# Down products of the second layer's last two tiles in seven products of halves, with their weight factors made during its first tile

## The edit

In the second and the third tile of the second layer (`k` from 16) the down product of a step is made with seven products of halves as well. A step's activated block has four quarters and its down weights have four blocks of 128x256. Four of the products (`live`) use three quarters and one sum of quarters and are made between the up products of the next step. The other three (`deferred`) use sums of quarters that are kept in memory of the core for all eight steps, and are made at the end of the tile. Each product is nine matmuls of 128x256. VectorE makes four sums of quarters a step (`pair_sum`), the low parts (`live_low`, and `late_low` for two steps at once), and at the end of a tile adds the parts of the output up (`join`). The negative side of the leaky activation moves to ScalarE (`below`) from `k = 17` on; in the first tile and at `k = 16` both steps of it are VectorE's.

The weight factors of the down product are made once, in `k` 9 to 15 of the first tile, in 64 steps of 128x256, 32 subtractions and 32 low parts (`down_step`) with 32 high parts on ScalarE (`down_high`), and stored to device memory; they are loaded from there through a ring of 14 slots in the last two tiles, 256 KB for each of the 56 products of a tile. The order of VectorE's and ScalarE's work in the first tile changes with it.

```diff
+    HALF = DM // 2
+    LIVE, LATE, RING = 4, 3, 14
+    NV = NW - 2
+    K_V = 2 * PER
...
+    def by_act(k):
+        return k > K_V
+
+    STEPS = 8 * PER
+    FIRST_STEPS, NEXT_STEPS = 5, 4
+
+    def steps(k, group):
+
+        if not PER < k < K_V:
+            return range(0)
+        at = (FIRST_STEPS + NEXT_STEPS) * (k - PER - 1)
+        cut = (at, at + FIRST_STEPS, at + FIRST_STEPS + NEXT_STEPS)
+        if k == K_V - 1:
+            cut = (at, at + FIRST_STEPS + 1, STEPS)
+        return range(cut[group], cut[group + 1])
+
...
+            def live(k, i):
...
+                for u in range(3):
+                    for m, (gi, wi) in enumerate(((0, 0), (0, 1), (1, 0))):
+                        mm = pe.matmul(unit(i, u), parts[q % 8][:, gi, u * 128:(u + 1) * 128],
+                                       w_ring[q % RING][:, HALF * wi:HALF * (wi + 1)],
+                                       start=(c == 0 and opens(i, u) and m == 0), stop=(c == PER - 1 and m == 2),
+                                       skip_group_check=True)
+                mm.then_inc(f_used, 1)
...
+            def deferred(v, d, c):
...
+                for u in range(3):
+                    for m, (gi, wi) in enumerate(((0, 0), (0, 1), (1, 0))):
+                        mm = pe.matmul(unit((0, 2, 0)[d], u), parts[q % 8][:, gi, u * 128:(u + 1) * 128],
+                                       w_ring[q % RING][:, HALF * wi:HALF * (wi + 1)],
+                                       start=False, stop=(c == PER - 1 and m == 2), skip_group_check=True)
+                mm.then_inc(f_used, 1)
...
-            for k in range(1, NK):
+            for k in range(1, K_V + 1):
                 multiply(k, 0)
                 multiply(k, 1)
                 for n in range(NOB):
                     gathers(k - 1, n)
                     if n + 2 < 7:
                         multiply(k, n + 2)
-            for n in range(NOB):
-                gather(NK - 1, n)
+            for k in range(K_V + 1, NK):
+                tile, c = divmod(k - K_V, PER)
+                if c == 0:
+                    multiply(k, 0)
+                    multiply(k, 1)
+                    deferred(tile - 1, 1, 2)
+                    deferred(tile - 1, 1, 3)
+                    multiply(k, 2)
+                    multiply(k, 3)
+                    deferred(tile - 1, 1, 4)
+                    deferred(tile - 1, 1, 5)
+                    multiply(k, 4)
+                    deferred(tile - 1, 1, 6)
+                    multiply(k, 5)
+                    multiply(k, 6)
+                    deferred(tile - 1, 1, 7)
+                else:
+                    multiply(k, 0)
+                    multiply(k, 1)
+                    live(k - 1, 0)
+                    multiply(k, 2)
+                    multiply(k, 3)
+                    live(k - 1, 1)
+                    multiply(k, 4)
+                    live(k - 1, 2)
+                    multiply(k, 5)
+                    multiply(k, 6)
+                    if c == PER - 1:
+                        live(k, 0)
+                    live(k - 1, 3)
+                if c == PER - 1:
+                    for i in range(1, LIVE):
+                        live(k, i)
+                    for n in range(PER):
+                        deferred(tile, 0, n)
+                    deferred(tile, 1, 0)
+                    deferred(tile, 1, 1)
+                    for n in range(PER):
+                        deferred(tile, 2, n)
+            for n in range(2, PER):
+                deferred(NV - 1, 1, n)
...
+            def below(k, n):
+
...
+                act.activation(at, of, ACT.Relu, scale=-1.0).then_inc(h_under, 1)
+                act.wait_ge(h_under, 4 * sum(map(by_act, range(PER, k))) + PLACE[n] + 1)
+                act.activation(at, at, ACT.Copy, scale=alpha[:, f:f + 1]).then_inc(h_below, 1)
...
+            def down_high(g):
+
+                m, at = divmod(g, 8)
+                if at in (0, 1, 3, 6):
...
+                    act.activation(down_part[j][:, 0:HALF].bitcast(F32R), down_sum[j == 1], ACT.Copy).then_inc(down_hi, 1)
...
+                if not by_act(k):
+                    dve.wait_ge(h_active, 4 * k + PLACE[n])
+                    dve.tensor_scalar(at, of, 0.0, alpha[:, f:f + 1], ALU.min, ALU.mult).then_inc(h_below, 1)
                 dve.wait_ge(h_below, 4 * p + PLACE[n] + 1)
-                dve.scalar_tensor_tensor(out=hidden(k, n), in0=of, scalar=0.0, in1=below,
-                                         op0=ALU.max, op1=ALU.add).then_inc(h_active, 1)
+                dve.scalar_tensor_tensor(out=hidden(k, n), in0=of, scalar=0.0, in1=at, op0=ALU.max,
+                                         op1=ALU.subtract if by_act(k) else ALU.add).then_inc(h_active, 1)
+
...
+            def pair_sum(k, n):
+
+                p, c = k - K_V, (k - K_V) % PER
+                a11, a21, a22, a12 = quarters
...
+                    dve.tensor_tensor(s1, a21, a22, ALU.add).then_inc(s_sums, 1)
...
+                    dve.tensor_tensor(late[2][c], a11, a21, ALU.subtract).then_inc(s_sums, 1)
...
+                    dve.tensor_tensor(late[0][c], s1, a11, ALU.subtract).then_inc(s_sums, 1)
...
+                    dve.tensor_tensor(late[1][c], a12, late[0][c], ALU.subtract).then_inc(s_sums, 1)
...
+            def live_low(k, i):
...
+                dve.tensor_tensor(parts[q % 8][:, 1], live_factor(i), parts[q % 8][:, 0].bitcast(F32),
+                                  ALU.subtract).then_inc(f_ready, 1)
+
+            def late_low(v, d, c):
+                q = turn(v, LIVE + d, c)
+                both = parts_two[q % 8 // 2]
+                dve.wait_ge(f_hi, event(q))
+                dve.tensor_tensor(both[:, 1], late_two[d][c], both[:, 0].bitcast(F32),
+                                  ALU.subtract).then_inc(f_ready, 1)
...
+            def join(v, n, wide, of, i):
...
+                dve.tensor_tensor(total[n][:, wide], of, total[n][:, wide], ALU.add).then_inc(joined, 1)
...
+            def down_step(g):
+
+                m, at = divmod(g, 8)
+                b11, b12, b21, b22 = (down_block(m, r, h) for r in range(2) for h in range(2))
+                t, u = down_sum
+                if at in (0, 1, 3, 6):
+                    to, of, less = {0: (t, b12, b11), 1: (u, b22, b12), 3: (t, b22, t), 6: (t, b21, t)}[at]
...
+                    dve.tensor_tensor(to, of, less, ALU.subtract).then_inc(down_made, 1)
+                else:
+                    j = {2: 0, 4: 1, 5: 2, 7: 3}[at]
+                    dve.wait_ge(down_hi, 4 * m + j + 1)
+                    dve.tensor_tensor(down_part[j][:, HALF:2 * HALF].bitcast(F32R), down_sum[j == 1],
...
-            for k in range(PER, NK):
-                w, c = divmod(k, PER)
-                last, new = w < NW - 1 and c == PER - 1, c == 0
+            for k in range(PER, K_V):
+                c = k - PER
+                last, new = c == PER - 1, c == 0
                 chain_sum(k, 0)
                 leak(k, 0)
                 if last:
-                    factor_low(w + 1, 0)
-                    factor_low(w + 1, 1)
+                    factor_low(2, 0)
+                    factor_low(2, 1)
                 if new:
-                    factor_low(w, 4)
+                    factor_low(1, 4)
                 quarter_low(k, 0)
+                for n in range(2):
+                    split_low(NP + 2 * c + n)
+                for step in steps(k, 0):
+                    down_step(step)
                 if last:
-                    factor_sum(w + 1, 3)
-                    factor_low(w + 1, 2)
+                    factor_sum(2, 3)
+                    factor_low(2, 2)
+                    factor_low(2, 3)
                 if new:
-                    factor_low(w, 5)
-                    factor_low(w, 6)
-                if last:
-                    factor_low(w + 1, 3)
-                if w < NW - 1 and 4 <= c < 7:
-                    factor_sum(w + 1, c - 4)
+                    factor_low(1, 5)
+                    factor_low(1, 6)
+                if 4 <= c < 7:
+                    factor_sum(2, c - 4)
                 chain_sum(k, 2)
                 leak(k, 2)
+                quarter_low(k, 2)
                 leak(k, 1)
-                quarter_low(k, 2)
                 chain_sum(k, 3)
                 quarter_low(k, 1)
-                if w == 1:
-                    for n in range(2):
-                        split_low(NP + 2 * c + n)
+                for step in steps(k, 1):
+                    down_step(step)
                 leak(k, 3)
                 quarter_low(k, 3)
-            for n in range(1, NOB, 2):
-                rows_copied(n)
+            for k in range(K_V, NK):
+                v, c = divmod(k - K_V, PER)
+                chain_sum(k, 0)
+                if k == K_V:
+                    factor_low(2, 4)
+                if c:
+                    leak(k - 1, 3)
+                    live_low(k - 1, 2)
```

(130 more changed lines are left out.)

378 lines of the change are left out of this document (337 added, 41 removed).

## The computation

```python
def reference(...):                      # q, k, v: (4, 8, 576, 64); all float32
    # windowed attention: softmax(q k^T / 8) over 0 <= i - j < 64, times v
    x = attn_out.transpose(0, 2, 1, 3).reshape(2304, 512)
    # first layer, d_ff = 2048
    h = x @ w_in_a;  r = max(h, 0);  x2 = (s * r * r + b) @ w_out_a
    # second layer, d_ff = 2048
    h = x2 @ w_in_b
    g = max(h, 0) + alpha * min(h, 0)
    return g @ w_out_b                   # (2304, 512)
```

## Baseline

| | |
|---|---|
| median of 3 runs | 843.31 us (843.09 to 843.37) |
| the profiled execution, its span | 843.27 us, 841.4 us |
| PE busy, PEld busy | 835.1 us (99%), 774.1 us (92%) |
| DVE busy, ACT busy | 531.7 us (63%), 363.2 us (43%) |
| chain that ended last | PE 98%, DMA 1%, DVE 1% |
| DMA | 148.58 MB, mean 177 GB/s; slices of 21 us reach 301 GB/s |
| granted TensorE clock | 1.00, and 9 in each of the 40 slices |
| second layer's `gather` (L779) | first matmul at 472.3 us, last at 837.9 us |
| `factor_low`, 128x768 on DVE (L1402) | mean 952 ns |
| `split_low` of a down weight, 128x512 on DVE (L1270) | mean 685 ns |

### Profiler output for the unedited kernel

How to read it: one execution, slowest core, us unless ns; L and a number is a source line. 1 busy time by engine, 2 the same in 40 slices (tenths; PEclk the granted TensorE clock), 3 DMA queues, 4 the chain that set the end, 5 groups by cost and what they waited for, 6 DMA issues and landing times.

```text
span 841.4 us, 14787 instructions
## 1 busy us (share of the span) xinstructions
PE 835.1 (99%) x5462; PEld 774.1 (92%) x5462; DVE 531.7 (63%) x1286; ACT 363.2 (43%) x889; POOL 14.7 (2%) x30
## 2 busy tenths in 40 slices
PE   8999999999999999999999999999999999999998
PEld 7999999999999999999999998888898898898887
DVE  7776676667667376667678565668554566554543
ACT  7666565565565344444445432235322234221221
POOL 6000000000000000000000000000000000000000
PEclk9999999999999999999999999999999999999999
DMA  6844368876454632787867765454654344644402
GB/s 233 266 159 146 113 207 301 287 229 219 157 170 139 222 118 76 270 267 272 267 213 244 245 199 157 143 142 123 225 157 119 113 125 113 191 122 115 121 4 76
DMA packets 81464, 148.58 MB, mean 177 GB/s; under 512 B 8432, under 2 KB 25584, under 8 KB 81392
## 3 DMA queue, kind: packets, MB, share of 16 engines
q1 hardware_dynamic: 81392, 147.63, 54.4%
HBM read 107.23 MB, written 40.37 MB: 175 GB/s over the span
## 4 chain that ended last, share of the span: by engine, by line
PE 98%; DMA 1%; DVE 1%; issue 0%; POOL 0%; SPq 0%; DVEq 0%; ACT 0%
PE hid L728 27%; PE hid L660 16%; PE acc L690 16%; PE acc L779 16%; PE acc L754 5%; PE bank_x L779 4%; PE bank_y L779 4%; PE bank_x L809 2%; PE bank_x L800 2%; PE bank_y L758 1%; PE bank_x L758 1%; PE bank_x L864 1%; PE bank_y L864 1%; DMA plain_mem<-in_qk 1%; PE bank_x L728 0%; PE bank_y L728 0%
## 5 line engine op out<-in xcount | busy, mean ns | idle before, releaser
L728 PE MATMUL hid<-split_mem 128*128 128x384 f32 x1302 | 256.2, 335 | 0.0
L728 PEld LDWEIGHTS hid<-split_mem 128*128 128x128 f32 x1302 | 228.3, 188 | 14.3
L779 PE MATMUL acc<-w_out,split_mem 128*128 128x512 f32 x576 | 148.3, 393 | 0.0
L660 PE MATMUL hid<-split_mem 128*128 128x384 f32 (+2 forms) x780 | 147.2, 337 | 0.0
L690 PE MATMUL acc<-split_mem,w_out 128*128 128x384 f32 x768 | 145.1, 337 | 0.0
L1061 ACT ACTIVATE split_mem<-plain_mem 128x384 fp32r<-128x384 f32 x128 | 67.3, 526 | 159.7 <-DVE plain_mem L1470 158.6
L660 PEld LDWEIGHTS hid<-split_mem 128*128 128x128 f32 x780 | 133.3, 188 | 2.5 <-issue 2.4
L690 PEld LDWEIGHTS acc<-split_mem,w_out 128*128 128x128 f32 x768 | 133.1, 188 | 1.2 <-issue 0.2
L779 PEld LDWEIGHTS acc<-w_out,split_mem 128*128 128x128 f32 x576 | 106.7, 188 | 16.9
L1453 DVE TENSOR_TENSOR plain_mem<-hid,plain_mem 128x384 f32<-128x384 f32 x72 | 40.1, 557 | 118.1 <-ACT plain_mem L1044 68.9
L1483 DVE TENSOR_TENSOR split_mem<-plain_mem,split_mem 128x384 fp32r<-128x384 f32 x128 | 70.8, 553 | 34.6 <-ACT split_mem L1061 34.2
(11 more groups left out here) (134 smaller groups left out, 891.0 us busy)
## 6 DMA issues: line engine op xcount, KB each, us to landing
split_mem<-factors_scratch SPq DMA_DIRECT2D x224, 256.0 KB, 2.9
factors_scratch<-plain_mem SPq DMA_DIRECT2D x88, 256.0 KB, 2.9
plain_mem<-in_qk SPq DMA_DIRECT2D x15, 640.0 KB, 5.7
plain_mem<-in_v SPq DMA_DIRECT2D x18, 512.0 KB, 4.1
plain_mem<-in_w_in_a SPq DMA_DIRECT2D x24, 256.0 KB, 3.2
factors_scratch<-split_mem SPq DMA_DIRECT2D x24, 256.0 KB, 3.4
plain_mem<-x_scratch SPq DMA_DIRECT2D x8, 768.0 KB, 5.5
out<-plain_mem SPq DMA_DIRECT2D x17, 256.0 KB, 3.5
```

Of the source, the lines that this page charges most:

```text
L660: mm = pe.matmul(hid[f % 2][:, at], w_in[:, f, wi, dc, :], x[t % 2][:, xi, dc, at], start=(dc == 0 and n == 0), stop=(dc == ND - 1 and n = ...
L728: mm = pe.matmul(product_bank(k, n)[:, 0:TILE], ring[k % 2][:, n, wi, cc * 128:(cc + 1) * 128], xc[n][:, xi, cc * TILE:(cc + 1) * TILE], s ...
L779: mm = pe.matmul(rows_bank[a][:, :], gq[k % 2][j][:, gi, a * 128:(a + 1) * 128], w_out[:, wi, 2 * c + j, :], start=(c == 0 and j == 0 and ...
```

## Measured

About level: a run takes 0.27% more time than it did.

The changed kernel takes 845.41 us (median of 7 runs, 843.89 to 846.61); the kernel before takes 843.09 us beside it (842.81 to 843.72). The ratio is 1.0027, with a 95% interval of 1.0015 to 1.0039: slower by 0.27%. The profiled execution took 843.89 us, its span is 842.0 us (before: 843.27 and 841.4 us). It is the fastest of the seven, so the trace explains 0.6 us of difference; the other 1.5 us up to the median are not read from any trace.

What follows compares the result with a forecast made beforehand. The prediction took TensorE to bound the kernel where the change acts: 843.3 - 15.7 + 3 + 1 + 3 + 0.7 = 835.3, rounded up to 836.0 us for the factor loads, range 830.0 to 842.0.

Steps and rivals of the forecast that it cites:

- TensorE's work: Second layer's down products: 63 matmuls of 128x256 replace 36 of 128x512, 1.0 us less a step, 15.7 us over 16 steps.
- waits in the new tiles: Steps with four live products, 11.5 us each: VectorE's operations run in chains with ScalarE, 1 us given to waits.
- the ends of two tiles: Last quarters pass through VectorE and ScalarE before their products: some 1.5 us a tile, 3 us for two.
- The end of the kernel: The last join and store, put at 0.7 us.
- Ordinary steps hold that: First tile, all steps but the last: VectorE's added 3.8 us a step fits, so no waits were charged.
- the last step of the first tile: VectorE, already busy 13.45 of 16 us, overflows with the added factor work: 3 us lost once.
- The rival that was named: Each short step waits over 1 us for VectorE, ScalarE or a factor load: 844 to 846 us; slower had chance 0.10.
- The factor loads: Loads of weight factors, wanting about 250 GB/s; for them the forecast was rounded up from 835.3 to 836.

## Afterwards

### Why the prediction was wrong

**The main cause of the outcome.** The new tiles gave what was foreseen, about 12 us, and the making of the weight factors in the first tile took 12.4 us back, because VectorE and ScalarE did it in their queues ahead of the sums and copies for which TensorE's two product banks wait. With 56 of the 64 factor steps left out and every transfer kept, the kernel took 833.4 us instead of 845.4; with all of them on the idle GpSimd, nothing left out, 834.4 us. In the first six of the steps with factor work it is the place in the queues: they lost 6.0 us, and 1.0 us with the same work in another order (839.0 us). In the last step of the tile and the one after it, which lost 6.3 us, place and amount of work were not told apart.

**Right in kind, mis-sized: TensorE's work.** It was said that 63 matmuls of 128x256 in place of 36 of 128x512 save 1.0 us a step, since weight loads of 188 ns overlap. They start 0.118 us apart in the live products (nine in 1.06 us), and 0.120 apart in the deferred ones (78 from 692.81 to 702.17 us). By the start-to-start times the 36 of a step had taken 6 x 1.39 = 8.34 us, and the 63 take 36 x 0.118 + 27 x 0.120 = 7.49 us: 0.85 us a step, 13.6 us over 16 steps where 15.7 were forecast. The term was mis-sized by 2.1 us, mainly through 0.116 for 0.118 to 0.120.

**Right, with a smaller size: waits in the new tiles.** 1 us was set down for waits in the short steps; there are none in the steps shown (11.57 us from step to step, 11.5 forecast) and 0.2 us in the whole list. 3 us were set down for the ends of two tiles. The last two tiles take 228.9 us (609.3 to 838.2) where they took 240.9 (597.4 to 838.3), 12.0 us less; what is left between that and 13.6 is 1.6 us. It is a remainder, not read from waits. The end of the kernel, with its join, was given 0.7 us: from the last matmul to the end of the span it is 3.8 us (838.2 to 842.0) instead of 3.1 (838.3 to 841.4).

**Wrong: the step "Ordinary steps hold that", which put nothing for waits there and cost 6.0 us.** The forecast added up VectorE's time in the first tile, 3.8 us more in a step of 15.6 us, found that it fits, and charged 3 us once for the last step, where it does not. The addition was right: the 64 steps kept VectorE busy for 26.3 us, with a mean of 0.42 us for one. In the ordinary steps (9 to 14 of the layer's numbering, 476 to 572 us) VectorE is busy 74.0 of 96 us, against 58.6 before, so it has 22 us to spare; and TensorE still loses time in all six but the first (99.9 us for 93.8). What was not asked is what stands in front of what. One such step, in the timeline of the changed kernel:

```profile
527.56 0.42 DVE L1965 TENSOR_TENSOR plain_mem<-plain_mem 128x256 f32<-128x256 f32 x1
528.01 0.42 ACT L1373 ACTIVATE plain_mem<-plain_mem 128x256 fp32r<-128x256 f32 x1 [1.09 <-DVE plain_mem L1965]
...
528.93 0.43 DVE L1965 TENSOR_TENSOR plain_mem<-plain_mem 128x256 f32<-128x256 f32 x1
529.39 0.42 ACT L1373 ACTIVATE plain_mem<-plain_mem 128x256 fp32r<-128x256 f32 x1 [0.95 <-DVE plain_mem L1965]
529.71 0.47 ACT L1302 ACTIVATE plain_mem<-hid 128x384 f32<-128x384 f32 x1
...
530.33 1.28 PE L910 MATMUL hid<-split_mem 128*128 128x384 f32 x6 [0.76 <-ACT plain_mem L1302]
```

ScalarE is idle for about 1 us twice, waiting for the next difference of weight blocks from VectorE (L1965) to make its high part (L1373), while the up product that it is to copy (L1302) has been ready since 528.2 us. TensorE's next product of that bank (L910) waits for the copy. The chain begins further back: VectorE's first difference stands behind the low part of a down weight, whose high part on ScalarE had waited 0.99 us for its load. ScalarE is busy for only 34.5 of the 96 us; it waits at the head of its queue. A second order of the same operations on the same engines took 839.0 us, 6.4 us less, with VectorE as busy as ever (75.4 of 96 us); in these six steps it lost 1.0 us where the change lost 6.0. The Trainium skill says the same in general, on the page "PSUM — Partial Sum Buffer", section "Engine vs sequencer instructions": the queues of ScalarE, VectorE and GpSimd are strictly first in, first out. This trace agrees: the copy, ready at 528.2 us, starts at 529.71 behind two high parts.

**Wrong in size: the last step of the first tile.** It was to overflow and cost 3 us. The last step and the one after it (steps 15 and 16) take 37.6 us instead of 31.3, 6.3 us more, with one wait of 3.67 us. It is again for ScalarE's copy: the product is ready at 579.5 us, and the copy starts at 583.95, behind high parts that wait for VectorE's differences and two high parts of the next tile. That wait costs more than itself: the granted clock is 0.58 on average in the 4.1 us behind it, between its two levels of 1.2 and 2.4 GHz:

```profile
580.00:584.50 4.50, 0.89 (x4) 0.38 (x2) 3.87 (x8) 3.01 (x6) 0.00 (x0) 1.00 0.49 175
584.50:588.60 4.10, 4.04 (x12) 3.62 (x13) 3.40 (x7) 0.52 (x1) 0.00 (x0) 0.58 0.23 59
```

Six up matmuls and six down matmuls behind the wait take 4.07 us (584.56 to 588.63) where they take 2.43 otherwise, 1.6 us lost. How much of these steps' loss is VectorE's amount of work (10 factor steps beside the next tile's four low parts and a sum) and how much its order stays open. Two other orders still lost 4.8 and 5.9 us here. With the last 8 factor steps on GpSimd and the splits of the down weights moved ahead of a sum they lost 5.7 us (839.2 us in all). With no factor work on VectorE and ScalarE at all the two steps lose 1.6 us.

**The rival that was named.** It was said that the time would end at 844 to 846 us if each short step of the new tiles waited over 1 us for VectorE, ScalarE or a load. The time is there, the mechanism is not: the new tiles have no such waits. The agreement in the number is luck, and the rival's sum was wrong as well: 843.3 - 15.7 + 16.8 (14 waits of 1.2 us) + 6.7 (the other costs) is 851.1 us, and only without the 6.7 is it 844.4.

**The sum as measured, by the profiled executions.** 841.4 - 13.6 (matmuls) + 1.6 (what is left in the last two tiles) + 12.4 (first tile) + 0.7 (end) - 0.5 (the first tile's earlier start, 471.8 against 472.3 us) = 842.0 us, the span. The forecast had 3 us where the 12.4 stand.

**Transfers.** The kernel moves 192.7 MB instead of 148.6. Storing 7 factors of 56 instead of all took 3.4 us off the changed kernel but only 0.9 us off the one without factor work. They lengthen waits that the queues have made; alone they cost little. The factor loads, for which the forecast was rounded up by 0.7 us, cost no wait.

### What to carry to other kernels

A sum of busy times says whether work fits on an engine and nothing about whether it fits at that place in its queue: for each operation that frees a buffer for the bottleneck engine, list what stands ahead of it on its own engine, and what those operations wait for in turn, one engine or one load further back. Work that nobody waits for soon belongs behind the operations with a deadline, and a chain of small steps that goes to and fro between two engines should not stand ahead of one; here it did best on an engine with an empty queue, though each step took about twice as long (GpSimd's 128x256 subtractions show 0.85 to 0.97 us, rough as its spans are, VectorE's 0.42, and the kernel was 11 us faster). A change that frees time in one stage should be costed with the stage that prepares for it.

### What the runs showed of the hardware

GpSimd slows VectorE, and not all of its operations alike. VectorE's groups at 470 to 595 us, first of the changed kernel, then of the one with all factor work on GpSimd:

```profile
L1982 DVE TENSOR_TENSOR split_mem<-plain_mem,split_mem 128x384 fp32r<-128x384 f32 x29 | 16.2, 557 | 13.9 <-ACT split_mem L1386 13.4
L1849 DVE TENSOR_TENSOR plain_mem<-hid,plain_mem 128x384 f32<-128x384 f32 x22 | 12.2, 555 | 3.9 <-PE hid L910 2.8 <-ACT plain_mem L1302 0.9
L1878 DVE TENSOR_SCALAR plain_mem<-plain_mem,consts 128x384 f32<-128x384 f32 x21 | 8.8, 419 | 0.5
```

```profile
L1975 DVE TENSOR_TENSOR split_mem<-plain_mem,split_mem 128x384 fp32r<-128x384 f32 x29 | 19.3, 664 | 13.8 <-ACT split_mem L1404 13.4
L1863 DVE TENSOR_TENSOR plain_mem<-hid,plain_mem 128x384 f32<-128x384 f32 x23 | 12.7, 553 | 9.8 <-PE hid L938 6.2 <-ACT plain_mem L1330 3.0 <-issue 0.5
L1892 DVE TENSOR_SCALAR plain_mem<-plain_mem,consts 128x384 f32<-128x384 f32 x23 | 12.9, 560 | 0.5
```

An operation with both inputs in SBUF (L1982, L1975) goes from 557 to 664 ns; the same with one input in PSUM (`hid`) stays at 555 and 553. The Trainium skill, page "SBUF — State Buffer", section "SBUF: two separate sides", states that the two engines share a pair of SBUF ports as an exclusive lock, and that it concerns VectorE's operations with two SBUF inputs, against GpSimd operations that read SBUF, and VectorE's operations in a mode that uses both ports. These two rows agree with the first of the two cases. The third, with one tensor and a scalar from SBUF, goes from 419 to 560 ns as well, while the same operation on a tensor in PSUM stays at 611 and 609; whether it runs in such a mode no row here tells. VectorE's factor steps had taken 26.3 us there (13.3 + 13.0), and its busy time fell from 74.0 to 67.1 of 96 us (476 to 572 us) all the same.

Matmuls of 128x256 with a weight load each run at 0.118 to 0.120 us from start to start, 78 in a row without a gap, although each weight load shows about 0.19 us: by the profile's records neighbouring loads overlap not only the matmuls but each other.

A wait of TensorE can cost more than its length. Behind waits of 3.67 us (the change) and 1.80 us (all factor work on GpSimd, the negative side of the activation on ScalarE) the granted clock was 0.58 and 0.57 for about 4 us, and each cost 1.6 us more; behind one of 1.12 us (all factor work on GpSimd) it stayed at 1.00.
